# Values from four matmuls instead of six, their parts summed outside PSUM, with a new order of the attention's steps

## The diff under test

For batches 1 to 3 a head's values come from one matmul per half of the queries: the high and the low part of v stand side by side as 128 weight columns, the high and the low part of the probabilities as 192 moving columns. The products of interest lie in three quadrants of the result. ScalarE copies two of them to x_add and x_new, VectorE adds the third and then both, and the sum is rounded from there, over three slots. The result takes two PSUM banks, so the transposes of these batches go into a bank of the scores. The group's steps move: scores at slot 12 + 3g, normalisation four slots later, transposes five, values seven. ScalarE rounds 11 of a batch's 56 weight blocks in place of VectorE.

```diff
...
 def batch_schedule(g):
 
-    scores = 14 + 3 * g
-    return scores, scores + 3, scores + 5
+    scores = 12 + 3 * g
+    return scores, scores + 5, scores + 7
 
 
 REST_X_AT = {6 + SLOTS * b: [b] for b in range(B - 1)}
 REST_X_AT[SLOTS * (B - 1) - 2] = [B - 1]
+
+
+def rounded_by_act(n):
+
+    slot = (n - LEAD) % SLOTS
+    return n >= LEAD and SLOT_AB <= slot < SLOT_Y and slot % 3 != batch_schedule(0)[2] % 3
+
+
+def rounded(n):
+
+    return sum(rounded_by_act(m) == rounded_by_act(n) for m in range(n + 1))
...
-        v_hi = sb("v_hi", [TK, 2, 2 * P], F32R)
-        v_lo = sb("v_lo", [TK, 2, 2 * P], F32R)
+        v_parts = sb("v_parts", [TK, 2, 2, 4, D], F32R)
         probs = sb("probs", [TQ, 2, 4, TK], F32)
-        pt_hi = sb("pt_hi", [TK, 4, TQ], F32R)
-        pt_lo = sb("pt_lo", [TK, 4, TQ], F32R)
+        pt = sb("pt", [TK, 4, 2, TQ], F32R)
+        x_new = sb("x_new", [P, SEG], F32)
+        x_add = sb("x_add", [P, SEG], F32)
...
-        turn_ps = psum("turn_ps", [P, 512])
-        o_ps = psum("o_ps", [P, 512])
-        rest_ps = [score_ps[:, i].rearrange("p j h k -> p (j h k)") for i in range(2)] + [turn_ps, o_ps]
+        o_ps = psum("o_ps", [P, 2, 512])
+        rest_ps = [score_ps[:, i].rearrange("p j h k -> p (j h k)") for i in range(2)] + [o_ps[:, i] for i in range(2)]
+
+
+        def v_high(b, t, j=slice(None)):
+            return v_parts[:, t, j, 0:4:3, :] if b else v_parts[:, t, j, 0:2, :]
+
+        def v_low(b, t, j=slice(None)):
+            return v_parts[:, t, j, 1:3, :] if b else v_parts[:, t, j, 2:4, :]
+
+        def turned_in(b):
+
+            bank = o_ps[0:TK, 1] if b == 0 else score_ps[0:TK, 0].rearrange("p j h k -> p (j h k)")
+            return bank[:, 0:4 * TQ].rearrange("p (n i) -> p n i", n=4)
+
+        def product(e, rows, part):
+
+            return o_ps[rows, e, 0:4 * TQ].rearrange("p (j h i) -> p j h i", j=2, h=2)[:, :, part, :]
+
+        def by_query(x, rows):
+            return x[rows, :].rearrange("p (j i) -> p j i", j=2)
...
             def low_ring(count, slot, raw_slot):
 
-                pool.wait_ge(w_hi_made, count)
+                pool.wait_ge(w_hi_by_act if rounded_by_act(count - 1) else w_hi_made, rounded(count - 1))
...
             def low_pt(b, g):
                 dve.wait_ge(pt_hi_made, groups(b, g))
-                dve.tensor_tensor(pt_lo[:], turn_ps[0:TK, 0:4 * TQ].rearrange("p (n i) -> p n i", n=4),
-                                  pt_hi[:].bitcast(F32), ALU.subtract).then_inc(pt_lo_made, 1)
+                dve.tensor_tensor(pt[:, :, 1, :], turned_in(b), pt[:, :, 0, :].bitcast(F32),
+                                  ALU.subtract).then_inc(pt_lo_made, 1)
...
+            def sum_x(b, g):
+                dve.wait_ge(x_parts_copied, groups(b - 1, g))
+                for e in range(2):
+                    rows = slice(64 * e, 64 * e + 64)
+                    dve.tensor_tensor(by_query(x_add, rows), product(e, rows, 1), by_query(x_add, rows),
+                                      ALU.add).then_inc(x_summed, 1)
+                dve.wait_ge(x_summed, 3 * groups(b - 1, g) - 1)
+                dve.tensor_tensor(x_new[:], x_new[:], x_add[:], ALU.add).then_inc(x_summed, 1)
+
+            def low_new_x(b, g):
+                dve.wait_ge(x_hi_made, groups(b, g))
+                pieces = zip(x_runs(x_lo, slice(0, P), g, x_new[:]), x_runs(x_hi, slice(0, P), g, x_new[:]))
+                for (whole, low), (_, high) in pieces:
+                    last = dve.tensor_tensor(low, whole, high.bitcast(F32), ALU.subtract)
                 last.then_inc(x_lo_made, 1)
...
-                crowded = n % SLOTS >= SLOT_AB
-                if not crowded:
-                    for group in groups_at(0, n - 1):
-                        normalise(*group)
...
                 for group in groups_at(1, n):
                     low_pt(*group)
-                if n + LEAD < B * SLOTS:
+                if n + LEAD < B * SLOTS and not rounded_by_act(n + LEAD):
                     high_ring(n + LEAD)
-                for group in groups_at(2, n):
-                    low_x(*group)
-                if crowded:
-                    for group in groups_at(0, n - 1):
-                        normalise(*group)
+                for group in groups_at(2, n - 1):
+                    sum_x(*group)
+                for group in groups_at(2, n - 2):
+                    low_new_x(*group)
+                for group in groups_at(0, n - 4):
+                    normalise(*group)
...
+            def high_ring(n):
+
+                act.wait_ge(w_landed[n % RAW], 16 * ((PRE_BLOCKS + n) // RAW + 1))
+                act.wait_ge(block_used, PRE_BLOCKS + n - RING + 1)
+                copy(w_hi[:, n % RING, :], w_raw[:, n % RAW, :]).then_inc(w_hi_by_act, 1)
...
+            def copy_parts(b, g):
+                act.wait_ge(pv_done, groups(b, g))
+                act.wait_ge(x_lo_made, groups(b, g - 1))
+                for e in range(2):
+                    rows, other = slice(64 * e, 64 * e + 64), slice(64 - 64 * e, P - 64 * e)
+                    copy(by_query(x_add, rows), product(e, other, 0))
+                    last = copy(by_query(x_new, rows), product(e, rows, 0))
+                last.then_inc(x_parts_copied, 1)
+
+            def high_new_x(b, g):
+                act.wait_ge(x_summed, 3 * groups(b - 1, g))
+                for whole, high in x_runs(x_hi, slice(0, P), g, x_new[:]):
+                    last = copy(high, whole)
                 last.then_inc(x_hi_made, 1)
...
                 for group in groups_at(2, n):
-                    high_x(*group)
+                    copy_parts(*group)
+                for group in groups_at(2, n - 2):
+                    high_new_x(*group)
...
+                if n + LEAD < B * SLOTS and rounded_by_act(n + LEAD):
+                    high_ring(n + LEAD)
...
+                if b > 0:
+                    pe.wait_ge(pt_lo_made, groups(b, max(g - 2, -1)))
...
+                if b > 0 and g < GROUPS - 1:
+                    pe.wait_ge(masked, groups(b, g + 1))
                 for n in range(4):
-                    last = pe.transpose(turn_ps[0:TK, n * TQ:(n + 1) * TQ], probs[:, g % 2, n, :], ident[:])
+                    last = pe.transpose(turned_in(b)[:, n, :], probs[:, g % 2, n, :], ident[:])
                 last.then_inc(turned, 1)
 
             def values(b, g):
                 t = g % 2
                 pe.wait_ge(pt_lo_made, groups(b, g))
                 pe.wait_ge(v_lo_made, groups(b, g))
-                if not at_start(b, g, 1):
+                if b > 0 and g > 0:
+                    pe.wait_ge(x_summed, 3 * groups(b - 1, g - 1) - 1)
+                elif not at_start(b, g, 1):
                     pe.wait_ge(x_lo_made, groups(b, g - 1))
                 for j in range(2):
-                    dst = o_ps[:, 0:4 * TQ].rearrange("p (e j i) -> p j e i", e=2, j=2)[:, j]
-                    terms = [(v_hi, pt_hi), (v_hi, pt_lo), (v_lo, pt_hi)]
-                    for n, (v, p) in enumerate(terms):
-                        last = pe.matmul(dst, v[:, t, j * P:(j + 1) * P], p[:, j:4:2, :],
-                                         start=n == 0, stop=n == len(terms) - 1)
+                    if b > 0:
+                        for e in range(2):
+                            last = pe.matmul(o_ps[:, e, 2 * TQ * j:2 * TQ * (j + 1)],
+                                             v_parts[:, t, j, 2 * e:2 * e + 2, :].rearrange("p q d -> p (q d)"),
+                                             pt[:, 2 * e + j].rearrange("p h i -> p (h i)"), start=True, stop=True)
+                        continue
+                    dst = o_ps[:, 0, 0:4 * TQ].rearrange("p (e j i) -> p j e i", e=2, j=2)[:, j]
+                    terms = [(v_high, 0), (v_high, 1), (v_low, 0)]
+                    for n, (v, part) in enumerate(terms):
+                        last = pe.matmul(dst, v(b, t, j).rearrange("p q d -> p (q d)"), pt[:, j:4:2, part, :], start=n == 0, stop=n == len(terms) - 1)
                 last.then_inc(pv_done, 1)
```

More of the change, by code:

```diff
@@ L217, in fused_kernel @@
         stored = [sem(f"stored{i}") for i in range(TMP)]
+        w_hi_by_act = sem("w_hi_by_act")
         w_hi_made, w_lo_made, block_used = sem("w_hi_made"), sem("w_lo_made"), sem("block_used")
@@ L226, in fused_kernel @@
         x_hi_made, x_lo_made = sem("x_hi_made"), sem("x_lo_made")
+        x_parts_copied, x_summed = sem("x_parts_copied"), sem("x_summed")
         h_scaled, g_made, g_hi_made, g_lo_made = sem("h_scaled"), sem("g_made"), sem("g_hi_made"), sem("g_lo_made")
@@ L402, in low_v @@
                 pool.wait_ge(v_hi_made, groups(b, g))
-                pool.tensor_tensor(v_lo[:, g % 2, :], v_raw[:, g % ATTN_RAW, :], v_hi[:, g % 2, :].bitcast(F32),
-                                   ALU.subtract).then_inc(v_lo_made, 1)
+                raw = v_raw[:, g % ATTN_RAW, :].rearrange("p (j e d) -> p j e d", j=2, e=2)
```

(35 more changed lines are left out.)

## What the kernel has to compute

```
scores = where(mask, (q @ k.T) / sqrt(64), -1e9)   # heads 0-3: the last 32 positions
attn = softmax(scores)                             # heads 4-7: every 4th of the last 128
x = (attn @ v) heads side by side                  # 2304 x 512
h = x @ w_in;  x1 = max(0.01 * h, h) @ w_out       # 512 -> 2048 -> 512
a = x1 @ w1;  b = x1 @ w2                          # 512 -> 1024
out = ((a * b) @ w3) @ w_out2                      # 1024 -> 1024 -> 512
```

## Baseline

| | before |
|---|---|
| median of 3 runs (lowest to highest) | 840.45 us (840.03 to 840.47) |
| profiled execution, its span | 840.61 us, 838.7 us |
| TensorE (PE) busy | 826.0 us, 98% |
| VectorE (DVE) busy | 523.4 us, 62% |
| ScalarE (ACT) busy | 353.6 us, 42% |
| GpSimd (POOL) busy | 474.5 us, 57% |
| granted TensorE clock | 0.999 |
| block rounding on VectorE (L466), 218 | 490 ns mean |
| leaky maximum on VectorE (L514), 64 | 690 ns mean |
| normalising product on VectorE (L495), in 212 to 370 us | 1123 ns mean |
| scores of group 0 in batch 1, start to the next block's start (296.08 to 296.55) | 0.47 us |

### Profiler output for the unedited kernel

The page is one execution under the profiler, slowest core; times in us unless marked ns, Lnnn a source line. Parts: engine busy times, 40 slices in busy tenths (PEclk is TensorE's granted clock), DMA queues, the critical chain, the costliest instruction groups (busy, mean ns, idle before and its releaser), DMA issues.

```text
span 838.7 us, 12098 instructions
## 1 busy us (share of the span) xinstructions
PE 826.0 (98%) x4160; PEld 677.8 (81%) x4160; DVE 523.4 (62%) x964; ACT 353.6 (42%) x969; POOL 474.5 (57%) x384
## 2 busy tenths in 40 slices
PE   7999999999999999999999999999999999999998
PEld 3555788888888888888888888888888888888887
DVE  2788568668963686688735876798278821145620
ACT  3786354446632454466324544564244400022211
POOL 5654578767754687767546777775434443233310
PEclk9999999999999999999999999999999999999999
DMA  9972654545444545543344554543422222212001
GB/s 237 244 196 83 205 155 136 156 128 143 115 114 114 142 130 150 158 136 109 102 127 143 144 139 138 148 131 87 132 64 63 63 76 63 63 51 77 1 20 57
DMA packets 59004, 99.36 MB, mean 118 GB/s; under 512 B 8768, under 2 KB 19008, under 8 KB 58944
## 3 DMA queue, kind: packets, MB, share of 16 engines
q1 hardware_dynamic: 54528, 93.87, 40.4%
q10 hardware_dynamic: 4416, 4.72, 1.6%
HBM read 91.75 MB, written 6.82 MB: 118 GB/s over the span
## 4 chain that ended last, share of the span: by engine, by line
PE 92%; DVE 3%; DMA 2%; issue 1%; ACT 1%; SPq 1%; POOL 0%; POOLq 0%; ACTq 0%
PE unit_ps L892 73%; PE score_ps L915 5%; PE o_ps L841 3%; PE o_ps L915 2%; PE turn_ps L915 2%; PE score_ps L820 2%; DMA qk_raw<-attn_qk 2%; PE unit_ps L854 2%; PE turn_ps L828 2%; DVE x_lo L507 1%; DVE probs L483 0%; DVE probs L480 0%; DVE stats L486 0%; ACT probs L651 0%; DVE pt_lo L500 0%
## 5 line engine op out<-in xcount | busy, mean ns | idle before, releaser
L398 POOL TENSOR_TENSOR w_lo<-w_raw,w_hi 128x512 fp32r<-128x512 f32 x224 | 324.7, 1458 | 296.1 <-DVE w_hi L466 287.5
L892 PE MATMUL unit_ps<-x_hi,w_hi 128*128 128x512 f32 x512 | 200.9, 392 | 0.0
L892 PE MATMUL unit_ps<-x_lo,w_hi 128*128 128x512 f32 x512 | 200.2, 391 | 0.0
L892 PE MATMUL unit_ps<-x_hi,w_lo 128*128 128x512 f32 x512 | 199.4, 389 | 0.0
L892 PE MATMUL unit_ps<-g_hi,w_hi 128*128 128x512 f32 x384 | 151.1, 394 | 0.0
L892 PE MATMUL unit_ps<-g_lo,w_hi 128*128 128x512 f32 x384 | 150.4, 392 | 0.0
L892 PE MATMUL unit_ps<-g_hi,w_lo 128*128 128x512 f32 x384 | 149.6, 390 | 0.0
L466 DVE CAST w_hi<-w_raw 128x512 fp32r<-128x512 f32 x218 | 103.8, 490 | 37.0 <-PE unit_ps L892 14.1
L892 PEld LDWEIGHTS unit_ps<-x_hi,w_lo 128*128 128x128 f32 x512 | 96.2, 188 | 20.8
L892 PEld LDWEIGHTS unit_ps<-x_hi,w_hi 128*128 128x128 f32 x512 | 96.3, 188 | 18.4 <-issue 0.2
L892 PEld LDWEIGHTS unit_ps<-x_lo,w_hi 128*128 128x128 f32 x512 | 96.3, 188 | 17.8 <-issue 0.2
(11 more groups left out here) (105 smaller groups left out, 1245.9 us busy)
## 6 DMA issues: line engine op xcount, KB each, us to landing
w_raw<-w SPq DMA_DIRECT2D x80, 256.0 KB, 2.9
qk_raw<-attn_qk SPq DMA_DIRECT2D x96, 208.0 KB, 3.9
w_raw<-w_in SPq DMA_DIRECT2D x64, 256.0 KB, 2.7
w_raw<-w_out SPq DMA_DIRECT2D x64, 256.0 KB, 2.7
w_raw<-w_c SPq DMA_DIRECT2D x32, 256.0 KB, 2.7
v_raw<-attn_v SPq DMA_DIRECT2D x48, 128.0 KB, 2.4
out_t<-tmp ACTq DMA_DIRECT2D x16, 256.0 KB, 3.3
m_raw<-w_last SPq DMA_DIRECT2D x8, 256.0 KB, 8.1
```

Of the source, the lines that this page charges most:

```text
L398: pool.tensor_tensor(w_lo[:, slot, :], w_raw[:, raw_slot, :], w_hi[:, slot, :].bitcast(F32), ALU.subtract).then_inc(w_lo_made, 1)
L892: last = pe.matmul(unit_ps[u % BANKS][:], w[:, s % RING, cols], m[:, k0 + k, 0:MAIN], start=first and k == 0 and n == 0, stop=final and k ...
```

## Measured

Slower: a run takes 4.2% more time than it did.

| | before | after |
|---|---|---|
| median (lowest to highest) | 840.46 us, 4 runs (840.03 to 840.96) | 874.75 us, 4 runs (874.39 to 876.94) |
| profiled execution's span | 838.7 us | 872.5 us |
| TensorE busy | 826.0 us, 98% | 828.9 us, 95% |
| VectorE busy | 523.4 us | 574.1 us |
| ScalarE busy | 353.6 us | 408.1 us |

The ratio is 1.0418, 95% interval 1.0406 to 1.0430. The predicted range, 834 to 847 us, does not hold the time.

A forecast was written before the change was run, and what follows sets the result against it. TensorE, busy for 98% of the span, was taken to bound the kernel: 840.45 - 7.9 for matmuls saved + 7 for waits in three batches + 0.5 for later groups, about 840. Predicted 840.0 us, range 834 to 847.

The forecast's parts named there:

- The gain of two matmuls a group: Values in the 36 groups after the first batch: four matmuls instead of six save 0.22 us each, 7.9 us in all.
- The wait at the first group of each batch: TensorE waits at slot 17 of three batches for group 0's normalisation, about 2.3 us, up to 2.8; some 7 us in all.
- The later groups: Groups after the first of each batch have margins of half a microsecond to one; 0.5 us allowed in all.
- The strongest way to the other side: Later groups' margins gone where VectorE is nearly full: 0.3 us wait in 33 groups adds 10 us, about 849; slower 0.38.
- The casts and sums off TensorE: Casts, copies and sums moved to ScalarE and VectorE cost nothing by themselves, but with the new order leave less slack.

## Review

### Why the prediction was wrong

The main cause of the loss: VectorE's normalisation moved late into the slot just ahead of the transposes, behind a weight rounding, and TensorE waited for it 27 times, 32.4 us in all. With the call moved ahead of that rounding, and nothing else changed, the kernel took 850.8 us instead of 874.8; moved to the head of the slot, 850.1.

- **The gain of two matmuls a group, sized at 7.9 us: right.** The values occupy 0.43 us instead of 0.65. Undisturbed groups follow each other by 9.52 us instead of 9.72 (transposes to transposes), 0.20 less, 7.2 us over 36 groups.

- **The wait at the first group of each batch, about 2.3 us and up to 2.8: right in cause, a little small.** It was 3.09 us. The copy of ScalarE behind the exponentials came 4.95 us after the one ahead of them, as in the kernel before. The sum was short in two terms, both on VectorE: the cast occupied 0.81 us where I had 0.49, and the product took 1.57 us where I had 0.69 (1.12 at most); that is 1.2 us, and the other terms gave 0.4 back.

- **What those waits did to the clock: missing in the sum.** After the first of them TensorE's clock stayed up. After the second and third it fell. The windows of the kernel after around the third: busy us (instructions) of TensorE, weight loads, VectorE, ScalarE and GpSimd, then the granted clock, DMA share, GB/s.

```profile
498.00:501.00 3.00, 0.07 (x1) 0.00 (x0) 2.93 (x5) 0.52 (x2) 2.20 (x2) 0.84 0.50 123
501.00:504.00 3.00, 2.84 (x9) 2.41 (x10) 2.09 (x5) 1.79 (x3) 0.41 (x1) 0.50 0.74 226
504.00:507.00 3.00, 3.00 (x9) 2.29 (x8) 0.11 (x1) 0.00 (x0) 2.92 (x3) 0.52 0.31 75
507.00:510.00 3.00, 3.00 (x17) 2.55 (x16) 2.30 (x4) 0.21 (x1) 1.17 (x2) 1.00 0.28 79
```

  A clock of 0.50 is the lower of the two levels, 1.2 instead of 2.4 GHz; TensorE was all but idle for the 3 us before. The Trainium skill (TensorE: Matmul & The Clock Gate, "What's actually happening") says that the throttled state is the default and that activity lifts it; these windows agree, 0.50 after the idle stretch and 1.00 again once the matmuls had run on. The groups after the three waits took 9.58, 11.22 and 12.27 us, so the lower clock cost 1.6 and 2.7 us, 4.3 in all.

- **The later groups, "margins of half a microsecond to one; I allow 0.5 us": this step failed.** 24 of the 33 later groups waited 23.1 us in all (32.4 less three times 3.09). Two things were not in the estimate. First, the order inside the slot: the rounding of a weight block stands just ahead of the normalisation, and the rounding is what GpSimd waits for to subtract that block's high part. So the product runs beside the subtraction; its median is 1.55 us instead of 0.69 without it, and it was slow in all 36 groups. With the normalisation ahead of the rounding the median was 0.69, nine groups had the slow form, and the waits were 11.0 us. The Trainium skill (SBUF — State Buffer, "Who interferes with whom") says that a VectorE instruction with two SBUF inputs contends with a GpSimd instruction that reads SBUF, and that the later one is held until the first ends; the trace agrees, with a product of 1.52 us from 347.58 that ends 0.55 us after the subtractions do at 348.55. Second, from the seventh group of a batch on, the list became a circle: transposes, ScalarE's rounding of them, their low part on VectorE, the sums, the steps behind them, the normalisation, the next transposes. Such a round takes 9.9 to 11.2 us, where TensorE's own work for a group takes 9.52 (9.02 for the last), and the chain that ended last holds 0.6 us of TensorE at most in each. In the groups before, the chain passes TensorE's block, the copies or exponentials on ScalarE and VectorE's list from the mask to the product; the sums are not on it. The estimate names margins and shows neither path.

- **The strongest way to the other side, 0.3 us of wait in each of 33 groups and 849 us: right in kind, too small.** The waits were about 1 us in each of 24 groups. It was left out of the sum; the row that would have raised it was there before the change, the product's mean of 1.12 us against an undisturbed 0.69, which the sum used only for the first group, as its upper bound.

- **The casts and sums off TensorE, said to "cost nothing by themselves": not so with this order.** With the normalisation at the head of its slot, cutting the sums to four of their 192 columns (the rest left out) took the time from 850.1 to 841.5 us. That 8.5 us is their price on VectorE; 2.8 us of it are waits for the product, 1.9 the waits for the low part of c (a times b), the rest is not listed as a wait. They aren't the main cause: the changed kernel with all its sums lost only 10.6 us against the kernel before once the normalisation stood ahead of the rounding. And the kernel before, given only the new slots and the new place of the normalisation, with six matmuls and no sums, took 893.4 us in its one run and waited 41.4 us in 36 groups, there behind the low part of x. Nor is the amount of VectorE's work: with the normalisation two slots earlier, behind the sums, it was busy 576.8 us against 574.1 in the change, and the kernel took 920 us, because the call then delayed the next group's mask, ScalarE's exponentials and the rounding behind them.

The account of the 34.3 us, an estimate: waits 32.4; 27 restarts at 0.16 to 0.22 (1.09 us lost from start to start for a wait listed as 0.93, 1.64 for one of 1.42), about 5.4; the lower clock 4.3; less 7.2 for the values; less 1.6, as the kernel before lost 0.5 us behind its first group in each batch (10.26 us to the second, where the others take 9.72) and the kernel after does not; 33.3. What stays open: the 1.5 us that the first group still waits at the head of the slot was not tried away, what ScalarE's eleven roundings a batch cost was not tried alone, and the 21 us that the new slots cost the kernel before with an earlier normalisation are placed (most of it behind the tenth group of each batch) but not explained.

### What to carry to other kernels

When a change moves a call in an in-order list, add up the whole path from one of its rounds to the next, through the other engines and through its own list, and compare it with the bottleneck's own time for one round; an allowance of 0.5 us for slack missed 23 us of waits here. Look at what the call just ahead releases on other engines: a rounding ahead of a two-input VectorE instruction released the GpSimd subtraction beside which it took 1.55 us instead of 0.69, and moving one call across that rounding gave back 24 us. "Earlier" is not safer by itself: the same call two slots earlier cost 45 us more.

### What the hardware showed that I had not expected

The same wait of 3.09 us ended three ways: the clock stayed at 1.00 after the first, mean 0.69 in the 3 us window after the second, and 0.50 after the third. A wait of 1.88 us was enough too: with the normalisation moved ahead of the rounding the clock went to 0.50 after two of three such waits, the two groups took 11.2 us where the third took 9.57, and the kernel 852.1 us, where its two runs at full clock took 849.1 and 849.5. After the waits of 1.47 us, with the call at the head of its slot, it stayed at 1.00. And the two-input product on VectorE took 0.69 us in 194 of the 384 places in all traces and 0.82 us or more in the rest, mostly 1.1 to 1.6: the slow ones are, without exception, those that began while a GpSimd instruction was running.
